# Pooling keys with a second VectorE addition, q and batch two loaded one stage later, values of batch one made in attention

## What was changed

Four edits.

- `vec_sums` takes two chunks at a time: the same additions as before for both (`vec_halves`), and then for both a second addition that adds column 1 onto column 0, with 256 results per partition. Each addition counts in `summed`, so TensorE waits for other numbers.
- `pe_pool` does one product for each cell in place of two.
- The two tiles of q and the first four chunks of batch two are issued by SP in `first_keys` and no longer in `constants`.
- Values of batch one: `pe_values` and `act_values` move from `first_keys` to the start of attention, behind the turn of the first tile of q. They now write the banks of `ps_out`, which the pooling of batch two uses too, so the first pooling of batch two waits until ScalarE has copied the values (`vcopied`).

VectorE's lists in attention move as well: the first pair of chunks now stands ahead of the maxima of the values, and the other chunks go in pairs.

```diff
-            for t in range(2):
-                sp.dma_start(k.q[:, t], k.q_tiles[t]).then_inc(k.q_loaded[t], 16)
-            for i in range(kv.PARTS):
-                kv.load(sp, 1, i)
...
+    def vec_sums(self, dve, b, i):
+
+        for x in (i, i + 1):
+            self.vec_halves(dve, b, x)
+        for x in (i, i + 1):
+            block, part, use, slot = self.place(b, x)
+            chunk = self.raw[:, slot, part]
+            dve.wait_ge(self.summed, 2 * (b * self.CHUNKS + i) + 1 + x - i)
+            self.nc.vector.tensor_tensor(chunk[:, :, 0, :], chunk[:, :, 0, :], chunk[:, :, 1, :],
+                                         ALU.add).then_inc(self.summed, 1)
...
-        pe.wait_ge(self.summed, b * self.CHUNKS + i + 1)
+        pe.wait_ge(self.summed, 2 * (b * self.CHUNKS + i - i % 2) + 3 + i % 2)
...
-            for s in range(2):
-                mm = self.nc.tensor.matmul(ps[:, half, at:at + self.CELLS], self.raw[:, slot, part, x, s, :],
-                                           self.cells[:], start=(s == 0), stop=(s == 1))
+            mm = self.nc.tensor.matmul(ps[:, half, at:at + self.CELLS], self.raw[:, slot, part, x, 0, :],
+                                       self.cells[:], start=True, stop=True)
...
         @block.sync
         def _(sp):
-            for i in range(kv.PARTS, kv.CHUNKS):
+            for t in range(2):
+                sp.dma_start(k.q[:, t], k.q_tiles[t]).then_inc(k.q_loaded[t], 16)
+            for i in range(kv.CHUNKS):
                 kv.load(sp, 1, i)
...
-            kv.pe_values(pe, 0, psV, False)
...
-            kv.act_values(act, 0, psV)
...
                         for i in POOLED[t][kb]:
+                            if i == 0:
+                                pe.wait_ge(kv.vcopied, 2)
                             kv.pe_pool(pe, 1, i, psO)
...
             turn_q(0, 0)
+            kv.pe_values(pe, 0, psO, False)
             pipeline(pe, body)
...
             high_q(0, 0)
+            kv.act_values(act, 0, psO)
             pipeline(act, body)
...
                 if isinstance(t, int) and t == 0:
+                    pool(0)
                     scales[0].vec_maxima(dve, kv.vcopied)
-                    pool(0, 1, 2)
                 if isinstance(t, int) and t == 1:
                     scales[0].vec_low(dve)
-                    pool(10, 11)
+                    pool(10)
...
-                    pool(3, 4, 5)
+                    pool(2, 4)
...
-                    pool(6, 7)
+                    pool(6)
...
-                    pool(8, 9)
+                    pool(8)
```

More of the change, by code:

```diff
@@ L389, in load, with vec_halves @@
                          self.loaded[slot * self.PARTS + part] if slot < self.BLOCKS else self.block_loaded, 16)
-    def vec_sum(self, dve, b, i):
+    def vec_halves(self, dve, b, i):
         block, part, use, slot = self.place(b, i)
@@ L478, in psum @@
             return ctx.enter_context(nc.psum_tensor(name, shape, F32))
-        psP, psK, psV = psum("ps_pooled", [P, 2, 512]), psum("ps_keys", [P, 2, 512]), psum("ps_values", [P, 2, 512])
+        psP, psK = psum("ps_pooled", [P, 2, 512]), psum("ps_keys", [P, 2, 512])
         psW, psG = psum("ps_w_srT", [P, C]), psum("ps_w_gate", [P, E])
@@ L490, in _ @@
         def _(dve):
-            for i in range(kv.CHUNKS):
-                kv.vec_sum(dve, 0, i)
+            for i in range(0, kv.CHUNKS, 2):
+                kv.vec_sums(dve, 0, i)
             kv.vec_keys(dve, 0, psK)
@@ L1279, in pool @@
                     for i in chunks:
-                        kv.vec_sum(dve, 1, i)
+                        kv.vec_sums(dve, 1, i)
                 if isinstance(t, int) and t == 0:
+                    pool(0)
                     scales[0].vec_maxima(dve, kv.vcopied)
-                    pool(0, 1, 2)
                 if isinstance(t, int) and t == 1:
                     scales[0].vec_low(dve)
-                    pool(10, 11)
+                    pool(10)
                 if isinstance(t, int) and t == 3:
```

## The computation

```python
B, C, H, W, r = 2, 128, 384, 32, 4
kv_pool = kv.reshape(B, H // r, r, W // r, r, C).mean(axis=(2, 4))   # cells of 4 x 4
kv_flat = kv_pool.reshape(B, -1, C) @ w_sr                            # 768 keys a batch
k = v = kv_flat
s = (q @ k.transpose(0, 2, 1)) / np.sqrt(C)
a = softmax(s)                                                        # q: 12288 rows a batch
x = (a @ v).reshape(B * S, D)
x = moe(x, w_gate, w1, w2)           # 8 experts, each token to one
x = moe2(x, expert_emb, tau, w1, w2)  # the same with cosine gating
```

## The kernel as it stood

| what | value |
|---|---|
| median of three runs | 1941.06 us |
| profiled execution | 1936.4 us, its span 1934.6 us |
| TensorE busy | 1840.5 us (95%) |
| VectorE busy | 1383.2 us (71%) |
| ScalarE busy | 1236.8 us (64%) |
| GpSimd busy | 791.9 us (41%) |
| mean granted TensorE clock | 0.97 of full speed |

### Profiler output for the unedited kernel

How to read it: one execution, slowest core, us unless ns; L and a number is a source line. 1 busy time by engine, 2 the same in 40 slices (tenths; PEclk the granted TensorE clock), 3 DMA queues, 4 the chain that set the end, 5 groups by cost and what they waited for, 6 DMA issues and landing times. The chain is left out here.

```text
span 1934.6 us, 64925 instructions
## 1 busy us (share of the span) xinstructions
PE 1840.5 (95%) x18785; PEld 1645.5 (85%) x18786; DVE 1383.2 (71%) x3563; ACT 1236.8 (64%) x2907; POOL 791.9 (41%) x1114
## 2 busy tenths in 40 slices
PE   5999999999999979999999999994999999999998
PEld 5888888888888868888888888883899999899997
DVE  2479899788888526777777777775566666666665
ACT  1367777778787636777777767663555555555554
POOL 0013333356766331445544554456233333333333
PEclk9699999999999969999999999997999999999999
DMA  7012222133444121222233211111111111111111
GB/s 278 12 49 84 90 88 68 43 105 121 129 130 121 55 76 29 68 77 70 75 75 78 47 45 45 47 41 40 44 49 49 49 49 42 45 49 49 46 49 27
DMA packets 108697, 132.17 MB, mean 68 GB/s; under 512 B 16302, under 2 KB 86074, under 8 KB 108608
## 3 DMA queue, kind: packets, MB, share of 16 engines
q1 hardware_dynamic: 78656, 83.38, 15.7%
q0 software_dynamic: 19328, 38.19, 6.0%
q10 hardware_dynamic: 10624, 9.46, 1.7%
HBM read 90.41 MB, written 42.39 MB: 69 GB/s over the span
## 5 line engine op out<-in xcount | busy, mean ns | idle before, releaser
L2143 DVE SCALAR_TENSOR_TENSOR hT_l<-ps_hidden,hT_l 128x512 f16<-128x512 f32 x412 | 282.4, 688 | 184.5 <-ACT hT_l L2100 162.6
L2100 ACT ACTIVATE hT_l<-ps_hidden 128x512 f16<-128x512 f32 x412 | 239.4, 596 | 227.8 <-PE ps_hidden L2042 224.7
L1849 DVE SCALAR_TENSOR_TENSOR hT_l<-ps_hidden,hT_l 128x512 f16<-128x512 f32 x412 | 282.0, 685 | 134.2 <-ACT hT_l L1797 115.9
L2182 POOL DMA_INDIRECT out<-out_rows_l,out_slots_l x206 | 200.0, 971 | 381.0 <-DVE out_rows_l L2151 338.0
L1797 ACT ACTIVATE hT_l<-ps_hidden 128x512 f16<-128x512 f32 x412 | 245.1, 595 | 172.1 <-PE ps_hidden L1730 113.3
L1730 PE MATMUL ps_hidden<-xT_l,W 128*128 128x256 f16 x2472 | 338.9, 274 | 1.1 <-DVE xT_l L1844 1.1
L2042 PE MATMUL ps_hidden<-xT_l,W 128*128 128x256 f16 x2472 | 338.6, 273 | 1.0 <-DVE xT_l L2129 1.0
L1744 PE MATMUL ps_y<-W,hT_l 128*128 x1648 | 307.6, 279 | 6.4 <-DVE hT_l L1849 6.4
L2056 PE MATMUL ps_y<-W,hT_l 128*128 x1648 | 293.3, 273 | 1.6 <-DVE hT_l L2143 1.6
L702 POOL DMA_INDIRECT rows<-att_rows,att_slots x192 | 189.8, 989 | 236.1 <-ACT exps L1166 97.4
L1521 POOL DMA_INDIRECT rows<-grp_rows,grp_slots x206 | 206.2, 1001 | 187.1 <-ACT grp_rows L1469 75.6
(11 more groups left out here) (223 smaller groups left out, 2909.9 us busy)
## 6 DMA issues: line engine op xcount, KB each, us to landing
x_l<-rows SPq DMA_DIRECT2D x206, 130.0 KB, 2.1
w_chunk<-in_moe_w SPq DMA_DIRECT2D x34, 512.0 KB
W<-in_kv SPq DMA_DIRECT2D x24, 512.0 KB, 8.8
q<-in_q SPq DMA_DIRECT2D x48, 256.0 KB
size_chunk<-in_moe_w SPq DMA_DIRECT2D x18, 512.0 KB
w_chunk<-in_moe_w ACTq DMA_DIRECT2D x16, 512.0 KB, 3.8
rows<-grp_rows,grp_slots POOLq DMA_INDIRECT x206
out<-out_rows_l,out_slots_l POOLq DMA_INDIRECT x206
```

The lines of the kernel that those rows point to most:

```text
L1849: nc.vector.scalar_tensor_tensor(out=hT[:, p, 1, :], in0=psH[:, (HP * h + p) % HB, :], scalar=0.0, in1=hT[:, p, 0, :], op0=ALU.max, op1=AL ...
L2100: nc.scalar.activation(hT[:, p, 0, :], psH[:, p, :], ACT.Relu).then_inc(h_high, 1)
L2143: nc.vector.scalar_tensor_tensor(out=hT[:, p, 1, :], in0=psH[:, p, :], scalar=0.0, in1=hT[:, p, 0, :], op0=ALU.max, op1=ALU.subtract).then ...
```

## Measured

The edit saved 1.4% of the run time.

The changed kernel takes 1915.1 us (median of four, 1912.2 to 1919.1), before 1941.6; the ratio is 0.986 with a 95% interval of 0.984 to 0.988, so 23 to 31 us faster. The same kernel in a second session took 1917.5 (0.988, 0.986 to 0.990). Forecast were 1918.6 us and a gain of 22.5 us. The profiled execution took 1919.1 us and is the slowest of its four; it is read for where things stand, and the medians for how much they are worth.

What follows compares the result with a forecast made beforehand. TensorE pooling was taken to bound `first_keys` and step 0, with SP setting the first border. Terms 14.0 + 2.1 - 1.4 + 8.5 - 2.4 + 1.7 = 22.5 us, from the median 1941.1 to 1918.6, range 1910 to 1926.

Steps and rivals of the forecast that it cites:

- end of pooling in first_keys: `first_keys` starts near 9.1 in place of 14.5 and its pooling ends at 23.2, before 37.2: 14.0 us earlier.
- values out of the block: End of `first_keys`: the border to attention waits for the low keys alone, no longer for the values: 2.1 us gained.
- values in attention: Start of attention: values stand behind the turn of q, scores start 3.7 us after the block, not 2.3: -1.4 us.
- ten chunks in step 0: Attention, step 0: half the pooling records go, 0.85 us a chunk, 8.5 us for ten chunks while VectorE delivers.
- new wait in step 1: Attention, step 1: TensorE waits 3.0 us for VectorE's chunk 10, before 0.58, so -2.4 us.
- two chunks and what follows: Attention, step 1: half the pooling records of the last two chunks go, 1.7 us gained.
- the border set by SP: `first_keys` starts when SP has finished issuing in `constants`; with fewer loads there, near 9.1 in place of 14.5.
- DMA as the next bound of `first_keys`: After the earlier start the engines follow DMA: about 1.3 us a chunk, against 0.95 on VectorE.
- the order of VectorE at the start of step 1 as the new wait: VectorE's chain from step 0's last maximum makes chunk 10 ready at 54.3, TensorE ready at 51.3: waits 3.0 us.
- both stretches: `first_keys` and the attention stretch from the clock's fall to after the last pooling, assumed at 1.2 GHz for as much work.
- the first rival: Earlier 2.4 GHz near 34 us: VectorE binds step 0, 2.2 us gained there and 3.3 in step 1, 1913.1 us; chance 0.30.
- the paragraph on the clock: Said the granted clock fell between 46 and 50, after TensorE's idle time, and rose in 84 to 86, after pooling.

Runs made afterwards that it cites:

- loads_back: The change with q and the first block of batch two issued in `constants` again; 1917.2 us, ratio to before 0.9891.
- swap10: The change with one VectorE swap in step 1: chunks 10 and 11 are added ahead of the low part of the values; 1910.9 us, ratio to before 0.9858.
- sums_only: The kernel before plus only the second additions and halved pooling products, loads and values not moved; 1920.7 us, ratio to before 0.9906.
- moves_only: The kernel before with loads and values one stage later, but one addition a chunk and two products a cell; 1924.1 us, ratio to before 0.9910.
- loads_only: moves_only with the values of batch one back in `first_keys`, so only q and batch two's first block issued later; 1934.6 us, ratio to before 0.9964.
- values_back: The change with the values of batch one made in `first_keys` again; 1916.7 us, ratio to before 0.9893.
- after_again: The changed kernel, unedited, run a second time; 1917.5 us, ratio to before 0.9881.
- moves_again: Second run of moves_only, unedited; 1924.0 us, ratio to before 0.9913.
- fill: The change with chunks 10 and 11 earlier in step 1, batch one's last two chunks unpaired, and unused wide TensorE products ahead of the keys; 1913.2 us, ratio 0.9862.
- warm: The change with eleven wide products, results unused, on TensorE in `constants`; 1913.8 us, ratio to before 0.9860.

## Review

### Why the prediction was right, and where it was off

Term by term, in the two profiles of the change (the starts are those of the first; `first_keys` began 1.3 us later in the second, which lies in its first term):

| step | forecast us | first profile us | second profile us | from |
|---|---|---|---|---|
| end of pooling in first_keys | 14.0 | 13.4 | 12.1 | 37.22 to 23.79 |
| values out of the block | 2.1 | 2.1 | 2.1 | attention starts 29.70, before 45.19 |
| values in attention | -1.4 | -0.2 | -1.1 | scores at 32.22, before 47.51 |
| ten chunks in step 0 | 8.5 | 10.6 | 11.0 | last scores row before chunk 10: 47.73, before 73.58 |
| new wait in step 1 | -2.4 | -2.8 | -2.8 | chunk 10 at 52.53, before 75.58 |
| two chunks and what follows | 1.7 | 2.1 | 1.5 | first mixing 70.39, before 95.55 |
| sum | 22.5 | 25.2 | 22.8 | |

Three of the four limits were right: the border set by SP (loads_back), DMA as the next bound of `first_keys` (the waits in VectorE's rows), and the order of VectorE at the start of step 1 as the new wait (swap10). The fourth was right only while the clock is low: the forecast had TensorE as the bound of step 0 and VectorE just in time, and in the run VectorE bound it.

The terms that were mis-sized are the third and the fourth, and both for one reason: "In my sum both stretches stay at 1.2 GHz for as much of the work as before". They did not. Where the pooling did run at 1.2 GHz, in sums_only, the fourth term came out at 8.9 (first scores at 38.38, last scores row before chunk 10 at 55.53); where turn and values mostly did, in the second profile, the third came out at -1.1.

The prediction named its own sign for this: a clock of 1.00 during step 0 would make the first rival right. It was 1.00 for 10 of the 15.5 us of step 0, and the rival's price for this step holds: it put chunk 10 at 52.1, the forecast at 54.3, and it came at 52.5. The rival's other 3.3 us, in step 1, did not come, since the clock fell again at 44.7. So the rival gave 2.7 us of its 5.5. I had put the chances at 0.52 against 0.30; the mechanism of step 0 was the rival's, and the total lies between the two. The medians of the two sessions gave 26.5 and 23.3 us; how near they came to 22.5 is in part luck, as a term with the wrong clock stands in the sum. The first term lost 0.6, since the border came 0.2 later than forecast and the last chunk landed at 20.8 and not at 20.2. One reading in the paragraph on the clock was loose: TensorE's idle time from 43.8 to 47.5 holds the turn of q (45.36 to 46.02).

What the sum could not see is that its terms do not add. The additions alone gave 18 us, the moves alone 17, together 23 to 27. With the pooling undivided, the place of the values decides whether step 0 runs at 2.4 or 1.2 GHz (moves_only against loads_only, 7 to 8 us at the landmark). With half the pooling left TensorE waits for VectorE in step 0 anyway, and the faster clock buys little (values_back, and after_again with its earlier fall). The moves' clock gain and the additions remove the same time.

The length of step 0, from the first scores to the last scores row before chunk 10, shows it:

| kernel | step 0 us |
|---|---|
| before | 26.1 |
| loads_only | 23.8 |
| sums_only | 17.2 |
| the change, two profiles | 15.5 and 15.1 |
| moves alone, two profiles | 14.1 and 13.8 |

With the moves in place, step 0 is longer with the second additions than without them. From moves_only to the change the landmark gains 9.5 us, 8.5 counted from the start of `first_keys`, and 8.2 of these are in `first_keys`. The second additions of batch two thus bought next to nothing here. A kernel with second additions for batch one alone was not run.

The Trainium skill ("TensorE: Matmul & The Clock Gate", section on the HAM clock gate) says that the slow state is the default and activity releases it. This stands as the prediction left it: 20 us of narrow pooling without a gap did not raise the clock.

### What to carry to other kernels

Halving TensorE's work in a stage hands the stage to whatever is next, here DMA and then VectorE; look there for the order that now waits: one swapped line on VectorE took 3.0 us off the landmark. Price a stretch at both TensorE clocks before adding its terms, since two edits that each win by the clock, or by making it matter less, do not add. And where a landmark early in the trace and the whole time disagree by a few us, look for a slow stretch of the clock elsewhere before blaming the edit.

### What the runs showed of the hardware that I had not expected

- Narrow pooling products (128x32 float32) follow each other after 0.213 us at 1.2 GHz and about 0.11 at 2.4 (16 records in 1.87 us in moves_again): their time follows the clock.
- In fill the clock fell at 13.9, some 3 us after TensorE's last long wait (0.62 us, ended at 10.74), in pooling and wide products with no gap above 0.14 us between them. In warm it fell at 12.2 after a mostly idle stretch (busy 1.52 of 4.00 us from 8 to 12). And in warm it rose at 29.2, while TensorE was idle after the keys (28.6 to 30.8); so the turn of q took 0.66 us right after keys at 1.2 GHz.
- The page's clock of 1.00 ahead of the first change in a trace can be wrong: the keys took 2.93 us under it, and 2.93 under a stated 0.50.
- The same program does not repeat its clock: the turn of q in attention took 0.66 us in one profile of the change and 1.11 in the other, and a slow stretch of 3.4 us behind one and the same wait of 2.3 us is in seven of fourteen profiles.
